# Attention head: the third tile's queries and keys ahead of w_in, its scores ahead of the first x, w_in split one tile later, and zero matmuls in two waits

### Which function is being tuned?

```python
# attention, per chunk of 32 queries
a = softmax(scale * q_c @ concat(mem_k, k[c-16 : c+32+8]).T)
x = a @ concat(mem_v, v_ctx)                      # B=2, S=768, 8 heads x 64
# gated feed-forward
h = gelu(x @ w_in); u, v = h[..., :512], h[..., 512:]
v_n = (v - mean(v)) / sqrt(var(v) + 1e-6) * g_ln
x = x + (u * (w_sg @ v_n + b_sg)) @ w_out
# experts: e = argmax(x @ w_gate), or the expert before it if the local gate is open
out = p[e] * (relu(x @ w1[e]) @ w2[e])            # 8 experts, 512 -> 1024 -> 512
```

### What does the change do?

Loads: the order was tile 0, tile 1, v half of w_in, tile 2 (queries and keys, then values, in each tile); now the queries and keys of tile 2 stand ahead of w_in, and its values behind it. Split: the high and low parts of the v half of w_in are made one tile later, on ScalarE behind the exponential of tile 2 and on VectorE behind its shift (the first low part ahead of tile 1's x, the other three behind it). TensorE: the scores of tile 2 stand ahead of the first transpose of x, and the first product with w_in stands behind the transposes of tile 1's x and tile 2's probabilities. The 36 bf16 products of zeros are replaced by three float32 ones (4, 4 and 2 blocks of 128 columns) ahead of the first scores, two (4 and 4) behind them and one (2) behind the scores of tile 2.

```diff
-        warm = sb("warm", [P, P], BF16)
+        warm = sb("warm", [P, P])
...
-        attention_chunks = [range(K)] + [range(0)] * (J - 2) + [range(K, NWIN)]
+        attention_chunks = [range(0), range(K)] + [range(0)] * (J - 3) + [range(K, NWIN)]
...
             for b in range(B):
                 for g in range(NATT if b else 0, J + (NATT - 1 if b + 1 < B else 0)):
-                    load_att(b * J + g)
-                    if b == 0 and g == 1:
+                    load_qk(b * J + g)
+                    if b == 0 and g == NATT - 1:
                         load_win(slice(FU, 2 * FU), s_winv)
+                    load_v(b * J + g)
...
                 for j in range(J):
                     if j + 1 < J:
                         scores_to_shifted(b, j + 1)
+                    if b == 0:
+                        for n in attention_chunks[j][0:1]:
+                            low_weight(n)
                     normalise(j)
                     if b == 0:
-                        for n in attention_chunks[j]:
+                        for n in attention_chunks[j][1:]:
                             low_weight(n)
...
+            def zeros(blocks):
+                mm(ps[:, X_T, 0:blocks * P], warm[:, :], warm[:, :].unsqueeze(1).to_broadcast([P, blocks, P]),
+                   start=True, stop=True)
...
-                        if b == 0 and i == 0:
-                            pe.wait_ge(s_wlo, K)
+                    if b == 0 and i == 0:
+                        pe.wait_ge(s_wlo, ks[-1] + 1)
...
                 if b == 0:
                     pe.wait_ge(s_warm, 1)
-                    for _ in range(NWARM):
-                        mm(ps[:, 7, 0:P], warm[:, :], warm[:, :], start=True, stop=True)
+                    zeros(4)
+                    zeros(4)
+                    zeros(2)
                     scores(b, 0)
+                    zeros(4)
+                    zeros(4)
                     transpose_prob(b, 0)
-                for j in range(J):
+                    scores(b, 1)
+                    values(0)
+                    scores(b, 2)
+                    zeros(2)
+                    transpose_x(0)
+                    transpose_prob(b, 1)
+                    values(1)
+                    transpose_x(1)
+                    transpose_prob(b, 2)
+                    v_product(0, first)
+                for j in range(0 if b else 2, J):
                     if j + 1 < J:
                         scores(b, j + 1)
                     if j >= 2:
```

More of the change, by code:

```diff
@@ L235, in build_program @@
         NCONST = 18 + B
-        NWARM = 36
         NFILL = 12
@@ L294, in _, with load_qk, load_v @@
         def _(sp):
-            def load_att(g):
+            QK = QW + KW
+            def load_qk(g):
                 if g >= NATT:
                     sp.wait_ge(s_av, g - NATT + 1)
-                n, qk = g % NATT, QW + KW
-                sp.dma_start(att[n][:, 0:qk], att_in[g // J, g % J, :, 0:qk]).then_inc(s_qk[n], 16)
-                sp.dma_start(att[n][:, qk:ATTW], att_in[g // J, g % J, :, qk:ATTW]).then_inc(s_att[n], 16)
+                sp.dma_start(att[g % NATT][:, 0:QK], att_in[g // J, g % J, :, 0:QK]).then_inc(s_qk[g % NATT], 16)
+            def load_v(g):
+                sp.dma_start(att[g % NATT][:, QK:ATTW], att_in[g // J, g % J, :, QK:ATTW]).then_inc(s_att[g % NATT], 16)
             def load_raw(e, parts):
@@ L336, in _ @@
                     sp.wait_ge(s_gated, (b + 1) * NX)
-                    load_att((b + 1) * J + NATT - 1)
+                    load_qk((b + 1) * J + NATT - 1)
+                    load_v((b + 1) * J + NATT - 1)
                 else:
```

### Where does the old version spend its time?

The page is one execution under the profiler, slowest core; times in us unless marked ns, Lnnn a source line. Parts: engine busy times, 40 slices in busy tenths (PEclk is TensorE's granted clock), DMA queues, the critical chain, the costliest instruction groups (busy, mean ns, idle before and its releaser), DMA issues.

```text
span 434.4 us, 9599 instructions
## 1 busy us (share of the span) xinstructions
PE 408.0 (94%) x3567; PEld 340.8 (78%) x3568; DVE 236.2 (54%) x412; ACT 191.2 (44%) x292; POOL 53.8 (12%) x71
## 2 busy tenths in 40 slices
PE   6598998999989999999996999999999999999992
PEld 5376888998778788999773788788888888878881
DVE  2756577534357626476587928851128283687110
ACT  2433776102214444342523628842258283785330
POOL 2100021000000002000002011320111312213110
PEclk9689999989999999999997999999999999999997
DMA  8769910001338150000855965991117648282110
GB/s 309 275 196 387 401 53 0 2 0 26 155 115 292 52 195 0 2 0 0 309 201 170 320 220 193 325 339 60 48 48 249 220 171 294 87 321 69 48 38 22
DMA packets 23677, 67.42 MB, mean 155 GB/s; under 512 B 1934, under 2 KB 1950, under 8 KB 23648
## 3 DMA queue, kind: packets, MB, share of 16 engines
q1 hardware_dynamic: 21024, 59.38, 37.9%
q0 software_dynamic: 2624, 7.63, 5.0%
HBM read 60.71 MB, written 7.08 MB: 156 GB/s over the span
## 4 chain that ended last, share of the span: by engine, by line
PE 84%; DVE 5%; DMA 4%; issue 2%; ACT 2%; SPq 0%; ACTq 0%; POOL 0%; DVEq 0%; POOLq 0%
PE ps L975 24%; PE ps L979 23%; PE ps L978 23%; PE ps L1222 3%; DMA win_f<-w_in 2%; PE ps L1028 2%; PE ps L997 2%; DMA raw<-w 2%; PE ps L1215 2%; PE ps L1094 1%; PE ps L1093 1%; PE ps L1041 1%; PE ps L1010 1%; PE ps L1129 1%; PE ps L1159 1%
## 5 line engine op out<-in xcount | busy, mean ns | idle before, releaser
L624 DVE TENSOR_TENSOR experts<-raw,experts 128x1024 f32 (+1 forms) x64 | 75.4, 1219 | 7.3 <-ACT experts L431 7.0
L431 ACT CAST experts<-raw 128x1024 f32 (+1 forms) x64 | 65.3, 1049 | 10.5 <-DMA raw<-w 6.7
L921 DVE TENSOR_TENSOR hT_lo<-ps,hT_hi 128x512 fp32r<-128x512 f32 x30 | 20.7, 691 | 80.5 <-ACT hT_hi L556 80.5
L975 PE MATMUL ps<-experts,xsT_hi 128*128 x120 | 47.9, 399 | 2.4 <-DVE xsT_lo L789 2.4
L975 PE MATMUL ps<-experts,hT_hi 128*128 x120 | 49.0, 409 | 0.0
L978 PE MATMUL ps<-experts,xsT_hi 128*128 x120 | 48.9, 407 | 0.0
L979 PE MATMUL ps<-experts,xsT_lo 128*128 x120 | 47.4, 395 | 0.0
L978 PE MATMUL ps<-experts,hT_hi 128*128 x120 | 46.8, 390 | 0.0
L979 PE MATMUL ps<-experts,hT_lo 128*128 x120 | 46.8, 390 | 0.0
L975 PE MATMUL ps<-wsg_hi,vn_hi 128*128 128x384 f32 x96 | 33.0, 344 | 1.5 <-DVE vn_lo L714 1.5
L397 POOL DMA_INDIRECT xs<-x,gidx x17 | 20.0, 1175 | 114.1 <-DMA x<-x_sb 54.6
(11 more groups left out here) (197 smaller groups left out, 802.6 us busy)
## 6 DMA issues: line engine op xcount, KB each, us to landing
raw<-w SPq DMA_DIRECT2D x32, 1024.0 KB, 5.6
att<-att_in SPq DMA_DIRECT2D x12, 768.0 KB, 5.6
att<-att_in SPq DMA_DIRECT2D x12, 512.0 KB, 7.2
x<-x_sb SPq DMA_DIRECT2D x12, 256.0 KB, 2.4
wsg_f<-w_sg SPq DMA_DIRECT2D x1, 2304.0 KB, 13.3
win_f<-w_in SPq DMA_DIRECT2D x2, 1024.0 KB, 9.3
wout_f<-w_out SPq DMA_DIRECT2D x1, 1024.0 KB, 15.5
woutT<-w_out_t SPq DMA_DIRECT2D x1, 1024.0 KB, 10.5
```

The source lines that it names most:

```text
L431: nc.scalar.copy(experts[:, ds(slot + place(c), CH)], raw[:, c * CH:(c + 1) * CH]).then_inc(s_hi, 1)
L624: nc.vector.tensor_tensor(experts[:, ds(slot + (place(c) + MAT // 2), CH)], raw[:, c * CH:(c + 1) * CH], experts[:, ds(slot + place(c), CH ...
L921: v.tensor_tensor(hT_lo[:, ks, :], ps[:, 3 + n, :].rearrange("p (k t) -> p k t", k=KF // 2), hT_hi[:, ks, :], ALU.subtract).then_inc(s_hT, 1)
L975: mm(bank, a_hi, b_hi, start=first, stop=False)
```

### How fast was the old version?

| what | value |
|---|---|
| time, median of 3 runs | 436.64 us (434.76 to 437.68) |
| profiled execution, its own time | 436.18 us |
| its span in the profile | 434.4 us |
| busy TensorE, VectorE, ScalarE | 94%, 54%, 44% of the span |
| mean granted TensorE clock | 0.966 of full |
| DMA, mean over the span | 155 GB/s |

### Faster or slower?

The kernel now needs 1.5% more time.

The changed kernel took 443.80 us (median of 4 runs, 441.64 to 446.31) beside 437.16 us for the kernel before (434.76 to 438.30, 4 runs): a ratio of 1.0151, 95% interval 1.0095 to 1.0208. It is slower by 1.5%. The profiled execution took 445.58 us.

A forecast was written before the change was run, and what follows sets the result against it. TensorE was taken to bound the kernel. The fourth tile's scores would start 1.5 to 2 us earlier at the low clock, 3 to 3.5 if zeros held it up; taking 2.5 us gave 434.1 us, range 431.5 to 437.3.

The forecast's parts named there:

- The step that failed, 1: After about 27 us TensorE hardly waits, so ending the head 2.5 us earlier moves the kernel's end nearly as much.
- The step that failed, 2: In the head, TensorE's 2.49 us "issue" wait before the rest of the second tile's values falls into the split wait.
- The step that failed, 3: In the head, the split's first two low parts come at 20 to 20.5 us, the first w_in product about 20.8.
- w_in was forecast to land at 15.5 us: Head loads: w_in lands at about 15.5 instead of 13.6 us, 768 KB ahead of it taking about 1.9 us.
- The 1.21 us that TensorE had waited for the third tile's queries and keys: In the head, this idle time goes, as those queries and keys now land where w_in landed.
- The float32 zeros: At the head's start, in the losing case, float32 zeros at a low clock hold up the first probabilities by 1 us.
- The clock was doubted: In the head, zeros holding the clock up would gain 3 to 3.5 us; doubted, as TensorE still waits some 3 us.
- The later split becomes the longer path: Strongest way to lose, in the head: TensorE idle and slow for 3 us more, about 438.5 us.

### Why was the prediction wrong?

The prediction said 434.1 us (431.5 to 437.3), with a head that ends 2.5 us earlier and a rest of the kernel that merely moves with it. The kernel took 443.8 us, 1.5% more than before. Of the 9.5 us between the two profiled executions 3.1 were lost ahead of the second batch and 6.2 in its attention.

**Main cause: the place of TensorE's code.** Replacing 36 bf16 products of zeros by six float32 ones took 48 instructions out of TensorE's stream at its start. Code arrives in reads of 16 KB (22 in the profile), and every later piece of code now begins at another instruction. Counted along the traces, TensorE had started 449, 705 and 1,473 instructions at the stops of the kernel before, and 449, 1,473, 1,729, 3,265, 3,521 and 4,033 at those of the changed one: always a multiple of 256 apart. In the second batch of attention, 100 us behind the last changed line, TensorE then stood still for 3.62 us in the middle of 64 small matmuls, at a moment when the DMA engines were loading an attention tile. TensorE's clock then fell to its lower level of 1.2 GHz (0.57 of 2.4 GHz on average from 138 to 142 us), and the tile took 1.56 us longer still (9.36 us from the third to the fourth tile's scores, less 4.18 in the kernel before, less the stop), and further stops of 0.75 and 0.36 us followed. Three runs show that it is the place, and not the new order alone. With 48 instructions of padding put behind the first batch, the changed kernel took 1.0048 (1.0012 to 1.0084) instead of 1.0151 (1.0095 to 1.0208) of the kernel before, with no stop in the second batch. With the padding ahead of the first scores it took 0.9966 (0.9927 to 1.0006). And the kernel before, with its own head, became 2.4% slower (1.0242, 1.0160 to 1.0325) when 208 instructions were added, which gives the same place modulo 256; it stopped 3.91 us behind the same matmul, and the products added cost about 1.3 of its 8.9 us.

What the place changes is how soon after TensorE enters a piece of code the load of an attention tile is issued. The traces of all eight kernels show it at the piece ahead of this stop. In the kernel before and three padded ones the load was issued 0.69 to 0.70 us after the entry; the read of the next piece began 1.5 to 1.7 us after it, and there was no stop. In the four kernels with the changed place the load came 0.39 to 0.40 us after the entry. In three of them the read began only after 5.3 to 5.7 us, with the stop; in the fourth, the kernel before with its 36 products of zeros replaced by six float32 ones, it began after 1.17 us, without one. That kernel took 1.0033 (0.9986 to 1.0079) of the kernel before, three runs at 436.3 to 437.6 us, the profiled one among them, and seven at 440.5 to 444.0. So the place makes the stop possible, but does not bring it in every execution.

The Trainium skill ("Runtime: NRT & Kernel Launch", Instruction fetch mechanics) says that code is refilled in blocks of 16 KiB, 256 instructions, over a DMA queue of the sequencer's own, and that the cost is mostly hidden. The traces agree on the size (0.36 MB in 22 reads; 46 + 12 + 8 + 8 + 128 + 12 + 38 = 252 weight loads and matmuls between two stops, with four further instructions of TensorE); that it is mostly hidden they do not bear out beside bulk loads.

**The step that failed, 1: "after about 27 us it hardly waits, so a head that ends earlier should move the end by nearly as much".** The waits of the kernel before were read as a property of the program, when some depend on where its code is cut. With the first low part of w_in moved behind x, the changed kernel's head came out 0.47 us ahead of the old one in the profiled run, and this run still ended 5.9 us later (442.06 us; the four runs lie between 437.26 and 444.54), behind the same stop of 3.62 us in the second batch.

**The step that failed, 2: the "issue" wait "falls into the wait for the split".** The prediction took the 2.49 us that TensorE stood in "issue" in the second tile's values as bound to those instructions, and expected them to come free. It was a wait for code (a read began 2.54 us ahead of its end), and the code was cut elsewhere: the changed kernel stopped for 2.98 us inside the third tile's scores, at 12.30 us, ahead of everything that hangs on the first x. VectorE then waited 5.27 us, up to 18.91, as the transposes of the first x now stand behind those scores. Nothing was saved.

**The step that failed, 3: the first low parts of w_in "at 20 to 20.5 us", the first product with w_in at 20.8 us.** The first low part was made at 22.12 and the product came at 25.09 us. The order had been read rightly (shift, exponential, split), but not what stands behind the split: the first low part was put ahead of the second tile's x on VectorE, and x waited for it, from the end of the shift at 20.92 to 22.73 us. So TensorE idled 2.94 us, the two transposes ran behind the split instead of ahead of it, and at the low clock. With that part behind x the transposes started at 21.40 instead of 23.47 us and the fourth tile's scores at 24.93 instead of 27.93 us.

**What held.** w_in was forecast to land at 15.5 us and did (issued at 3.59, 11.9 us to landing); ScalarE never waited for it, as it first reached the split at 21.49 us. The 1.21 us that TensorE had waited for the third tile's queries and keys went away. The float32 zeros, feared to hold up the first probabilities by 1 us, did so by 0.14 (8.87 and 8.73 us). The clock was doubted rightly: it fell in spite of the zeros, after the stop (0.50 from 16 to 18 us) and again in the wait for x (0.50 from 23 to 29 us). "The later split becomes the longer path" was named as the way to lose, and is a part of the loss: 2.53 us in the head of the profiled run, of 9.5 us. It was priced at 438.5 us, less than a third of the loss that came, as the second batch was thought safe.

**What stays open.** That the load holds the read up is inferred from the timing of reads and loads, not shown by itself: no run moved the load alone. The runs of one kernel spread by some 9 us (the kernel before 433.9 to 443.4 over 25 runs), which would fit a race between a code read and a load, but only one execution of each was profiled. Whether the head's remaining loss is worth 0.3% was not resolved: with padding and the low part behind x the ratio was 1.0021 (0.9977 to 1.0065).

### What carries over to other kernels?

Where an engine runs many tiny instructions beside bulk loads, count the instructions that a change adds or removes ahead of them: a stop in "issue" in the middle of a run of equal matmuls was here a wait for code, and it moved when the count changed. Before blaming an edit's order for a loss far behind it, pad the stream back to its old length with products that cost little (0.85 us for 48 instructions here), and compare. And where a split is moved later, look at what the splitting engine does next: one low part of 0.69 us ahead of x, with the wait for its high part, held the whole chain up by 1.8 us.

### What did the hardware show that was not expected?

A stop for code of 2 to 4 us appears only where some 250 instructions pass quickly: 64 pairs of weight load and matmul took 0.86 us, and no such stop shows where a matmul streams 512 columns at 0.23 us each. The stop ended 2.2 to 2.6 us after a read of code had begun, each time. One stop of 3.62 us was followed by a stretch at the low clock, so that it cost 5.2 us. And the first products of zeros are not cheap: a float32 product of 512 columns is two matmul instructions, which took 4.44 us for three products (4, 4 and 2 blocks) at the kernel's start.
